# A new operand order for the output product: operands in product order, three raw buffers, a ring of ten, and an earlier load

## What was changed

The operands of the output product are numbered from 1 in the order in which PE multiplies them, and ACT and DVE prepare them in that order. There are three raw buffers in place of two, and the ring has ten entries in place of twelve; the third buffer takes the room of the two entries. The load of the second group's `a` is issued right after the last W3 load and waits for product T2 of the last quad, not for its B22. The part T3 to B22 of the last two W3 chunks is split by DVE in two steps, T3's block first. DVE multiplies the last quad's `a1` and `a2`, which POOL did. In the steady loop DVE and ACT stand six and seven operands ahead, and output stores are issued before the next load.

```diff
-O_LO = (slice(0, 4), slice(4, 7))
+O_LO = (slice(0, 4), slice(4, 7), slice(4, 5), slice(5, 7))
-O_RING, O_SETS = 12, 3
-O_LEAD = 5
+O_RING, O_SETS, RAWS = 10, 3, 3
+O_LEAD, O_FIRST = 6, 12
...
+PRODUCT_O = {prod_o(g, i): (g, i) for g in range(NG) for i in range(7)}
...
             def load_a(g):
...
                 elif g == 1:
+                    sp.wait_ge(mm_done, prod_no(NQ - 1, T2))
+                elif g == 2:
                     sp.wait_ge(mm_done, prod_no(NQ - 1, B22))
                 else:
-                    sp.wait_ge(oa_lo, 7 * (g - 1))
+                    sp.wait_ge(oa_lo, prod_o(g - RAWS, B22))
...
                     load_w3(q - FIRST_Q[k])
+                if q == NQ - 1:
+                    load_a(1)
...
-            load_a(1)
+            load_a(2)
             store_a(NQ - 1)
             for g in range(NG):
-                if g + 2 < NG:
-                    load_a(g + 2)
                 if g:
                     store_out(g - 1)
+                if g + RAWS < NG:
+                    load_a(g + RAWS)
...
             w3_sums(GQ - 1)
-            products(NQ - 1)
...
             value1(NQ - 1)
+            last_a1 = buffers(NQ - 1)[3][:, 0:width(NQ - 1)]
+            ...
+            nc.vector.tensor_tensor(last_a1, last_a1, buffers(NQ - 1)[0][:, 0:width(NQ - 1)], ALU.mult).then_inc(a1_done, 1)
             gate2(NQ - 1)
             w3_split(GQ - 1, 0)
-            w3_split(GQ - 2, 1)
-            oa_split(4)
-            w3_split(GQ - 1, 1)
+            oa_split(5)
+            w3_split(GQ - 2, 2)
+            w3_split(GQ - 1, 2)
+            last_a2 = buffers(NQ - 1)[4][:, 0:width(NQ - 1)]
+            ...
+            nc.vector.tensor_tensor(last_a2, last_a2, buffers(NQ - 1)[2][:, 0:width(NQ - 1)], ALU.mult).then_inc(a2_done, 1)
+            o_u2(0)
+            oa_split(6)
+            oa_sums(1, T1)
+            oa_sums(1, T3)
+            oa_sums(1, T2)
+            oa_split(7)
+            oa_split(8)
+            o_22(0)
+            oa_split(9)
+            o_u2(1)
+            w3_split(GQ - 2, 3)
+            w3_split(GQ - 1, 3)
+            oa_split(10)
+            oa_sums(0, B22)
+            oa_split(11)
+            oa_sums(2, T1)
+            oa_sums(2, T3)
+            oa_split(O_FIRST)
+            for n in range(O_FIRST - O_LEAD + 1, 7 * NG + 1):
...
+                if n + O_LEAD <= 7 * NG:
+                    group, i = PRODUCT_O[n + O_LEAD]
+                    oa_split(n + O_LEAD)
```

More of the change, by code:

```diff
@@ L211 @@
 O_HI = ((slice(0, 2), 0), (slice(2, 4), 2), (slice(4, 7), 4))
-O_LO = (slice(0, 4), slice(4, 7))
+O_LO = (slice(0, 4), slice(4, 7), slice(4, 5), slice(5, 7))
 O_LO_ORDER = [(n, part) for n in range(CB // 2 - 2) for part in range(2)]
-O_LO_ORDER += [(CB // 2 - 2, 0), (CB // 2 - 1, 0), (CB // 2 - 2, 1), (CB // 2 - 1, 1)]
-O_RING, O_SETS = 12, 3
-O_LEAD = 5
+O_LO_ORDER += [(n, part) for part in (0, 2, 3) for n in (CB // 2 - 2, CB // 2 - 1)]
+O_RING, O_SETS, RAWS = 10, 3, 3
+O_LEAD, O_FIRST = 6, 12
 W3_FIRST = 43
@@ L269, in prod_o, with sum_o, weights_part @@
     return product_no(g, i, NG - 1)
-def entry_o(p):
-    return (p + 7) % O_RING
-ENTRY_FREE = ((NQ - 7, B22), (NQ - 7, B22), (NQ - 1, B11), (NQ - 1, T2), (NQ - 1, T2), (NQ - 1, T1), (NQ - 1, B21),
-              (NQ - 1, T3), (NQ - 1, T3), (NQ - 1, T4), (NQ - 1, B22), (NQ - 1, B22))
+PRODUCT_O = {prod_o(g, i): (g, i) for g in range(NG) for i in range(7)}
+def sum_o(g, i):
+    if i == B22:
+        return 4 * g + 7 if g < NG - 1 else 4 * NG
+    return 4 * g + {T1: 0, T3: 1, T2: 2}[i] + (0 if g else 1)
+def entry_o(p):
+    return (p + 6) % O_RING
+def weights_part(n, i):
+    if i in (B11, B21, T1, T2):
+        return n, 0
+    if n < CB // 2 - 2:
+        return n, 1
+    return n, 2 if i == T3 else 3
+ENTRY_FREE = ((NQ - 7, B22), (NQ - 7, B22), (NQ - 1, B11), (NQ - 1, T1), (NQ - 1, B21), (NQ - 1, T3), (NQ - 1, T3),
+              (NQ - 1, T4), (NQ - 1, B22), (NQ - 1, B22))
 LATE_SUM = {0: 2, 1: 3, 2: 4, 3: 5}
@@ L343, in build @@
         OA, at = place("OA", ring_at, [P, O_RING, 2, CB // 2, P], F32R)
+        araw, Z, ost = [None] * RAWS, [None] * 2, [None] * O_SETS
+        araw[1], at = place("araw1", at, [P, CB, TG])
         assert at <= free_at and quad_end + 2 * 7 * QC * 4 <= STAT_END
-        araw, Z, ost = [None] * 2, [None] * 2, [None] * O_SETS
         araw[0], at = place("araw0", free_at, [P, CB, TG])
@@ L348, in build @@
         assert at <= a21_at
-        araw[1], at = place("araw1", (GQ - 1) * 2 * 7 * QC * 4, [P, CB, TG])
+        araw[2], at = place("araw2", (GQ - 1) * 2 * 7 * QC * 4, [P, CB, TG])
         assert at <= sw_end
@@ L468, in build @@
         w3_raw, w3_sum, w3_hi, w3_lo = sem("w3_raw"), sem("w3_sum"), sem("w3_hi"), sem("w3_lo")
-        araw_in = [sem("araw_in0"), sem("araw_in1")]
+        araw_in = [sem(f"araw_in{i}") for i in range(RAWS)]
         oa_sum, oa_hi, oa_lo = sem("oa_sum"), sem("oa_hi"), sem("oa_lo")
@@ L592, in source_o @@
             n = CB // 2
-            return araw[g % 2][:, m * n:(m + 1) * n, half * P:(half + 1) * P]
+            return araw[g % RAWS][:, m * n:(m + 1) * n, half * P:(half + 1) * P]
         def operand_o(p, lo):
@@ L606, in wait_entry_o @@
         def wait_entry_o(eng, p):
-            if p < O_RING:
-                eng.wait_ge(mm_done, prod_no(*ENTRY_FREE[p]))
+            if p <= O_RING:
+                eng.wait_ge(mm_done, prod_no(*ENTRY_FREE[p - 1]))
             else:
-                eng.wait_ge(mo_done, prod_o((p - O_RING) // 7, (p - O_RING) % 7))
+                eng.wait_ge(mo_done, p - O_RING)
         def flat(t, half):
@@ L762, in load_a @@
                     sp.wait_ge((a1_st, a2_st)[which][parity], count)
-                sp.dma_start(araw[g % 2][:, :, :], a_d[:, :, tok:tok + TG]).then_inc(araw_in[g % 2], 16)
+                sp.dma_start(araw[g % RAWS][:, :, :], a_d[:, :, tok:tok + TG]).then_inc(araw_in[g % RAWS], 16)
             def store_out(g):
@@ L1291, in oa_split @@
             def oa_split(p):
-                g, i = p // 7, p % 7
+                g, i = PRODUCT_O[p]
                 if i in (B11, B21, T4):
-                    act.wait_ge(araw_in[g % 2], 16 * (g // 2 + 1))
+                    act.wait_ge(araw_in[g % RAWS], 16 * (g // RAWS + 1))
                 else:
-                    act.wait_ge(oa_sum, 4 * g + {T1: 1, T3: 2, T2: 3, B22: 4}[i])
+                    act.wait_ge(oa_sum, sum_o(g, i))
                 wait_entry_o(act, p)
@@ L1315, in _ @@
                 if q == NQ - 1:
-                    oa_split(2)
                     oa_split(3)
+                    oa_split(4)
                 if q > NQ - 5:
@@ L1329, in _ @@
                 if q == NQ - 4:
-                    oa_split(0)
+                    oa_split(1)
                 if q == NQ - 2:
-                    oa_split(1)
-            oa_split(4)
+                    oa_split(2)
+            oa_split(5)
             w3_split(GQ - 1)
-            oa_split(5)
             silu2(NQ - 1)
@@ L1351, in o_11 @@
                 nc.scalar.activation(block_o(g, 0, 0), OBANK[g % 2][0][:, 0:QC], ACT.Copy).then_inc(o11_done, 1)
[L1353 to L1360, removed]
+            o_copy_p1(0)
+            for n in range(6, 10):
+                oa_split(n)
+            o_11(0)
+            oa_split(10)
+            o_copy_p1(1)
+            for n in range(11, O_FIRST + 2):
+                oa_split(n)
+            for n in range(O_FIRST - O_LEAD + 1, 7 * NG + 1):
+                group, i = PRODUCT_O[n]
+                if i == B11:
+                    o_copy_p1(group)
+                if i == B21:
+                    o_11(group)
+                if n + O_LEAD + 1 <= 7 * NG:
+                    oa_split(n + O_LEAD + 1)
         @block.vector
@@ L1625, in w3_split @@
                 j, blocks = O_CHUNKS[n], O_LO[part]
-                dve.wait_ge(w3_hi, len(O_HI) * n + part + 2)
+                dve.wait_ge(w3_hi, len(O_HI) * n + (3 if part else 2))
                 dve.wait_ge(w3_sum, 4 * (n + 1))
@@ L1631, in oa_split @@
             def oa_split(p):
-                dve.wait_ge(oa_hi, p + 1)
-                nc.vector.tensor_tensor(operand_o(p, 1), source_o(p // 7, p % 7), f(operand_o(p, 0)), ALU.subtract).then_inc(oa_lo, 1)
+                dve.wait_ge(oa_hi, p)
+                nc.vector.tensor_tensor(operand_o(p, 1), source_o(*PRODUCT_O[p]), f(operand_o(p, 0)), ALU.subtract).then_inc(oa_lo, 1)
             def oa_sums(g, which):
@@ L1640, in oa_sums @@
                 if which == T1:
-                    dve.wait_ge(araw_in[g % 2], 16 * (g // 2 + 1))
+                    dve.wait_ge(araw_in[g % RAWS], 16 * (g // RAWS + 1))
                     if g == 1:
@@ L1645, in oa_sums @@
                 elif which == T3:
-                    dve.wait_ge(oa_sum, 4 * g + 1)
+                    dve.wait_ge(oa_sum, sum_o(g, T1))
                     nc.vector.tensor_tensor(a21, a11, a21, ALU.subtract).then_inc(oa_sum, 1)
                 elif which == T2:
```

(58 more changed lines are left out.)

## The computation

```python
def attn(q, k, v):                      # (8, 8, 576, 64)
    q_s = softmax(q, axis=-1); k_s = softmax(k, axis=2)
    kv = einsum('bhsd,bhse->bhde', k_s, v)
    return einsum('bhsd,bhde->bhse', q_s, kv)
x = attn(q, k, v)                       # as 4608 x 512
r = maximum(x @ moe_w_in, 0.0)          # 512 x 2048
x = (r * r) @ moe_w_out                 # 2048 x 512
xn = x / sqrt(mean(x * x) + 1e-6) * rms_g
g, val = xn @ w_gate, xn @ w_val        # 512 x 1536 each
a = g * (1.0 / (1.0 + exp(-g))) * val
out = a @ w_out                         # 1536 x 512
```

## Where the time went without the edit

| what | before |
|---|---|
| time, median of 3 runs (lowest to highest) | 1665.97 us (1665.57 to 1666.49) |
| the profiled execution: its time, its span | 1665.29 us, 1663.5 us |
| PE matmul busy | 1643.8 us, 99% |
| PE weight load (PEld) busy | 1496.7 us, 90% |
| DVE busy | 1156.9 us, 70% |
| ACT busy | 616.7 us, 37% |
| POOL busy | 595.7 us, 36% |
| `araw<-a_scratch`, 1536 KB, median from issue to landing | 6.8 us |
| output product's matmuls, 128x256 | L1995 to L1997 |
| first and last of these | start at 1378.6 us and about 1660.1 us |

### Its profile

How to read it: one execution, slowest core, us unless ns; L and a number is a source line. 1 busy time by engine, 2 the same in 40 slices (tenths; PEclk the granted TensorE clock), 3 DMA queues, 4 the chain that set the end, 5 groups by cost and what they waited for, 6 DMA issues and landing times.

```text
span 1663.5 us, 27042 instructions
## 1 busy us (share of the span) xinstructions
PE 1643.8 (99%) x10246; PEld 1496.7 (90%) x10246; DVE 1156.9 (70%) x1749; ACT 616.7 (37%) x1056; POOL 595.7 (36%) x470
## 2 busy tenths in 40 slices
PE   7999999999999999999999999999999998999999
PEld 6999999999988888888888989988988988999999
DVE  6687667666667778888766565546556568877775
ACT  5544334433323333333333333333333344334332
POOL 3554324332002225432237644555555552000000
PEclk9999999999999999999999999999999999999999
DMA  7675545554552353344342323232331244434441
GB/s 262 201 242 182 176 157 191 182 170 145 202 176 89 120 173 120 119 123 125 118 142 70 109 88 134 70 134 75 108 102 63 99 143 163 145 121 149 153 137 54
DMA packets 151745, 230.10 MB, mean 138 GB/s; under 512 B 11840, under 2 KB 75840, under 8 KB 151616
## 3 DMA queue, kind: packets, MB, share of 16 engines
q1 hardware_dynamic: 151616, 228.38, 41.5%
HBM read 143.39 MB, written 84.93 MB: 137 GB/s over the span
## 4 chain that ended last, share of the span: by engine, by line
PE 93%; POOL 2%; DVE 2%; issue 1%; ACT 1%; DMA 0%; SPq 0%; DVEq 0%; POOLq 0%; ACTq 0%
PE bank L1819 16%; PE bank L1820 16%; PE bank L1821 16%; PE bank L1905 7%; PE bank L1906 7%; PE bank L1907 7%; PE bank L1995 5%; PE bank L1996 5%; PE bank L1997 5%; PE bank L1812 2%; PE bank L1792 1%; PE bank L1808 1%; PE bank L1840 1%; PE bank L1841 1%; PE bank L1842 1%
## 5 line engine op out<-in xcount | busy, mean ns | idle before, releaser
L1819 PE MATMUL bank<-TR,SW 128*128 128x512 f32 (+1 forms) x840 | 308.5, 367 | 0.3 <-DVE TR L1554 0.3
L1821 PE MATMUL bank<-TR,SW 128*128 128x512 f32 (+1 forms) x840 | 308.7, 368 | 0.0
L1820 PE MATMUL bank<-TR,SW 128*128 128x512 f32 (+1 forms) x840 | 308.6, 367 | 0.0
L1819 PE MATMUL bank<-TAR,SA 128*128 128x288 f32 x784 | 249.1, 318 | 0.1
L1820 PE MATMUL bank<-TAR,SA 128*128 128x288 f32 x784 | 231.2, 295 | 0.0
L1821 PE MATMUL bank<-TAR,SA 128*128 128x288 f32 x784 | 230.4, 294 | 0.0
L1905 PE MATMUL bank<-GH,W 128*128 128x512 f32 x576 | 224.2, 389 | 0.4 <-DVE GH L1459 0.4
L1906 PE MATMUL bank<-GH,W 128*128 128x512 f32 x576 | 224.2, 389 | 0.0
L1907 PE MATMUL bank<-GH,W 128*128 128x512 f32 x576 | 224.2, 389 | 0.0
L1145 ACT ACTIVATE GH<-g 128x512 fp32r<-128x512 f32 x144 | 91.1, 634 | 241.6 <-DVE g L1454 161.6
L1995 PE MATMUL bank<-SW,OA 128*128 128x256 f32 x630 | 179.0, 284 | 0.0
(11 more groups left out here) (176 smaller groups left out, 3309.4 us busy)
## 6 DMA issues: line engine op xcount, KB each, us to landing
h_scratch<-hb SPq DMA_DIRECT2D x128, 288.0 KB, 2.6
hst<-h_scratch SPq DMA_DIRECT2D x144, 256.0 KB, 2.7
araw<-a_scratch SPq DMA_DIRECT2D x18, 1536.0 KB, 6.8
a_scratch<-group SPq DMA_DIRECT2D x72, 256.0 KB, 2.0
xst<-xn_scratch SPq DMA_DIRECT2D x10, 1024.0 KB, 5.1
xn_scratch<-x SPq DMA_DIRECT2D x9, 1024.0 KB, 5.4
a_scratch<-group SPq DMA_DIRECT2D x48, 192.0 KB, 1.9
out<-ost SPq DMA_DIRECT2D x36, 256.0 KB, 2.1
```

The source lines that it names most:

```text
L1819: nc.tensor.matmul(ps[:, 0:w], w_hi[:, cc], x_hi[:, c], start=opens and c == 0, stop=False, skip_group_check=True)
L1820: nc.tensor.matmul(ps[:, 0:w], w_lo[:, cc], x_hi[:, c], start=False, stop=False, skip_group_check=True)
L1821: last = nc.tensor.matmul(ps[:, 0:w], w_hi[:, cc], x_lo[:, c], start=False, stop=c == 1, skip_group_check=True)
```

## Measured

The edit hardly moved the run time (-0.18%).

| | before | after |
|---|---|---|
| time, median of 20 runs (lowest to highest) | 1665.46 us (1663.74 to 1666.49) | 1661.82 us (1660.8 to 1666.03) |
| ratio, with its 95% interval | | 0.9982 (0.9976 to 0.9988) |
| profiled execution: its time, its span | 1665.29 us, 1663.5 us | 1664.02 us, 1662.3 us |
| first output matmul starts | 1378.61 us | 1380.59 us |
| last output matmul ends | 1660.22 us | 1658.96 us |

The kernel is 3.64 us faster by the medians and about 3.0 us by the ratio, whose interval reaches from 2.0 to 4.0 us. The profiled execution of after is one of its longer ones: it reads a granted clock of 0.83 between 20 and 30 us, in code that the change does not touch, and its output product begins 2 us later. So the traces are compared by the stretch from the first output matmul to the last. It is 3.24 us shorter, which lies between the two figures for the gain.

What follows compares the result with a forecast made beforehand. PE was taken to bound the output product, with DVE late where it begins. From 1666.0 us, less 5.8 us for the transition, plus 0.8 us for small waits, it forecast 1661.0 us, range 1659.6 to 1664.0.

Steps and rivals of the forecast that it cites:

- the transition: Where the output product begins: 1.38 and 3.04 us of PE idle plus 1.4 us of low clock, 5.8 us in all.
- 1.4 us of low clock: After the gap before B11 of group 1: clock at 0.50 for about 3.3 us, costing some 1.4 us.
- small waits: At T2 of group 1, with T3 nearly as tight: 0.8 us of the gain left uncollected.
- the gain is over 0.2%: Whole kernel: chance 0.78 of being faster by over 0.2%, 0.16 within 0.2%, 0.06 slower by over 0.2%.
- the early load: Data of group 1's operands, asked for some 7 us earlier; no separate size given.
- T3's inputs: Group 0: inputs of T3 ready at about 1388.5, before PE is ready near 1390.3.
- the tight places: T2 of group 1, its split ending near 1394.4 just when PE comes to it; T3 of group 1 nearly as tight.
- the order: DVE at the transition: work in the order of PE's needs, T3's W3 blocks first, o_u2 ahead of group 1's operands.
- POOL as DVE's neighbour: Two W3 splits on DVE: 4.21 us down to about 2.2; DVE gains two multiplications of about 0.7 us each.
- The steady part: Output product after the transition: unchanged by three buffers and a ring of ten, since DVE has a fifth of its time free.
- The way to a slower kernel: Ring of ten: 0.3 us lost in each of 18 groups, 5.4 us, beside a 3 us gap at T2; 1668 us.

## Afterwards

### Why the prediction was right, and where two of its steps were not

The main cause of the gain, 3.64 us by the medians: with its operands prepared in PE's order and their data loaded earlier, PE no longer idles for 3.04 us before B11, the first product of group 1, and its clock no longer falls to half behind that gap. Idle time of PE in the output product fell from 4.42 to 2.86 us, 1.56 us. The low clock cost 1.55 us before and is gone: the 18 matmuls of B11 from 1397.10 took 3.76 us, where the 18 of product B21 in the changed kernel, also behind an idle period but at full clock, took 2.21 us. Together that is 3.1 of the 3.24 us by which the stretch from the first output matmul to the last shrank.

- **What there was to gain.** The prediction put 5.8 us on the transition: 1.38 and 3.04 us of idle and 1.4 us of low clock. That holds nearly. With two more edits, told below, PE never waited, and the stretch was 275.52 us against 281.61 before, 6.1 us less. The low clock was costed with 7 matmuls in a microsecond against 11 at full clock, but these counts take in the matmuls that are under way at the ends of a window. From start to start a matmul took 0.21 us at the low clock and 0.12 us at the full one; so the phase cost 1.55 us and not 1.4.
- **How much of it would come.** It predicted 1661.0 us and kept 0.8 us for small waits; the changed kernel took 1661.82 us and has 2.86 us of waits. This is the term that was too small, for two reasons that follow. The time came out closer than the gain: 5.0 us were forecast and 3.64 measured, and 0.5 us of the difference are hidden since the kernel before took 1665.46 us by 20 runs and not the 1666.0 us of the first three. Whether the gain is over 0.2%, as the prediction held likely, the runs leave open: it is 0.22% by the medians and 0.18% by the ratio, with 0.12 to 0.24% as its interval.
- **The missed step: the early load.** The prediction counted the earlier load of group 1's data as a plain benefit, issued some 7 us earlier. Measured from the first output matmul it is issued 4.5 us earlier (0.2 against 4.7 us) and lands 2.9 us earlier (9.3 against 12.2 us), since it now takes 9.1 us and not 7.5. It also stands ahead of the last quad but one's stores, which land 7.9 to 8.5 us after issue instead of 2.0 us. ACT's copy of the first output product waits for them, and PE idles 1.80 us before B21 of group 0. The addition that T3 needs behind the same copy ended 11.6 us after the first output matmul, where the prediction put T3's inputs at 9.9 us. In three other kernels with the early load and this wait, PE idled 0.74, 1.49 and 2.18 us at the same product, so the size of this loss differs from kernel to kernel and run to run. With that wait taken away and nothing else changed, this idle was gone and the stretch fell from 278.37 to 277.42 us.
- **The missed step: o_21.** The prediction looked at T2 and T3 of group 1 as the tight places. There PE never waited in the changed kernel, which is in part luck: PE came to T2 late from the idle before B21, and with that idle taken away it waited 0.79 us at T2 in one kernel and not at all in another, where the load landed earlier. In the changed kernel it waited 1.06 us at T2 of group 2, for an addition of group 0 on DVE, o_21, which frees the bank that T2 writes. The addition ran from 1414.09, though the product that it adds, T4 of group 0, was done near 1406.9, seven products of 2.16 us behind 1391.77; DVE's new order has two splits and a sum ahead of it. With this addition moved forward alone the idle was gone and the stretch was 277.45 us. With both losses removed the kernel took 1659.26 us, and the kernel before beside it 1665.86 us.
- **Order or load.** The prediction credited the order first and the load beside it. Neither carries the gain alone. The new order with the load at its old place took 0.9992 of the time before (0.9983 to 1.0001): B11 and T2 of group 1 waited 0.45 and 2.30 us for data, and the clock fell. The early load with the old order took 0.9993 (0.9984 to 1.0002): B11 waited 2.92 us for DVE, and the clock fell. Before, DVE's order hid the load: the data landed 12.2 us after the first output matmul, and the split that needed them ran 17.5 us after it.
- **POOL as DVE's neighbour.** The prediction said that two W3 splits would shrink from 4.21 to about 2.2 us. That was so in kind: with the last quad's two multiplications back on POOL, a W3 split and an operand split took 4.28 us in place of 2.18. But it was off the path, for the stretch was 278.29 against 278.37 us.
- **The steady part.** It was to stay as it is, and did: PE 100% busy from 1500 to 1600 us, with ten entries in the ring. The way to a slower kernel that the prediction named, 0.3 us of waiting for ring entries in each of 18 groups, did not come about.

### What to carry to other kernels

When an engine waits at the start of a stage, list everything that the next few products need, data, operands and bank releases, and compare each with the time at which it is wanted; mending one alone may only show the next. A load that is moved forward is moved ahead of something: look at which stores and loads are issued just behind it, at who waits for them, and at whether that wait is needed. Count a gap on TensorE together with the low clock that may follow it: here about half of the gain was the clock.

### What was not expected of the hardware

- Idle periods of 3.04, 2.92 and 2.30 us on PE were followed by some 3 us at a granted clock of 0.50, that is 1.2 GHz; idle periods of 2.18, 1.80, 1.49 and 1.38 us in the same stage were not. Each of the three longer ones also had a shorter idle period, of 0.45 to 1.38 us, in the 5 us ahead of it, and the one of 2.18 us had none; so it is not shown that the length alone decides. The Trainium skill, "TensorE: Matmul & The Clock Gate", section "Part 1: The HAM clock gate", describes a gate that sets the clock by how busy the engine has been, with a half-rate state; the 0.50 of these windows agrees.
- The issue of a store on SP took 3.39 us instead of 0.33 while two 1.5 MB loads were under way, as the timeline of SP in the changed kernel shows:

```profile
1385.89 3.39 SPq L754 DMA_DIRECT2D a_scratch<-group  x1
```

It is a store of quad 47, for which PE did not wait.
